# A spectral mixer with a gated layer: the sequence transform by a prime-factor map

## The chip, the cores and the metric

One core of a Trainium2 chip runs the whole kernel. The metric is device time in microseconds (us) of one execution; a kernel's time is the median of its runs.

## What is computed

The input `x` (4 x 3008 x 256) goes through a two-dimensional DFT over sequence and width, of which the real part is kept; each of the 12032 tokens then goes through two dense layers with SiLU between.

```python
X = np.fft.fft(x, axis=1)          # 3008 points
X = np.fft.fft(X, axis=2).real     # 256 points
h = X.reshape(12032, 256) @ w_in   # 256 x 2048
g = h * (1.0 / (1.0 + np.exp(-h)))
out = g @ w_out                    # 2048 x 256
```

## The kernel before

**The transform.** 3008 = 47 x 64. The sequence is read as 47 rows of 64; a 47-point transform over the rows, twiddle factors, then a 64-point transform. Before the first, the width is folded: the two halves of each row of 256 are added and subtracted (`fold_chunk`, L312), since the result is real and only sums and differences are needed. The 256-point transform over the width is multiplied into `w_in` once at the start (`transform_weights`, L439). Of the 47 output rows `k1` only 24 are computed, the others follow by symmetry; each makes two tokens a column (plus and minus), so the 3008 tokens of a batch become 3 tiles of up to 512 columns (482, 512, 512).

**Order of the work.** A batch has 48 units, numbered `r` (16 blocks of the hidden width for each of 3 tiles). In a unit, TensorE (PE) does `layer1(r)`, 6 matmuls into one half of a ring of two PSUM halves (two 512-column banks each), and `layer2(r - 3)`, 12 matmuls into four accumulators. All these are products of split numbers: each operand has a rounded part `hi` and a remainder `lo`, and three products are summed (`split_product`, L395). VectorE (DVE) makes `h` out of the ring (`make_h`, L644: one operation to `base`, two to `h`, which frees the half), ScalarE (ACT) takes SiLU of it twice (`g`, `g_hi`, L542 and L544), and GpSimd (POOL) forms the remainder `g_lo` (`split_g`, L322). `g` has two buffers, `g_hi` and `g_lo` three.

Between units stand other jobs, in an order written out by hand (`schedule`, L55), and each takes the next half of the ring, so that with a job between them two successive units use the same half. `even` and `odd` jobs are the 64-point transform of a later tile (`dft64`, L382): 8 f32 matmuls each, with a 128 x 128 piece of `a_in` stationary and 64 columns of a table `twiddle` moving. The table differs for each `k1` and holds the twiddle factors. They stand behind units 4 and 5, 20 and 21, 38 and 39. The job `dft47` does one of 8 chunks of the next batch's 47-point transform (`dft47_chunk`, L359): 6 matmuls of 512 columns, with a 96 x 96 table stationary. In the last batch there are no `dft47` jobs and no jobs for a tile after the last.

For a chunk of the next batch, POOL folds it 5 units ahead of the job (two additions of 96 x 512), ACT rounds it 3 units ahead (`round_x`, L572), and DVE forms the remainder 2 units ahead (`rest_x`, L681). ACT copies the result out of the ring (`copy_a`, L523), it is stored to `a_scr` in device memory and comes back in another order as `a_in` (`store_a`, L195; `load_a`, L202). All transfers are issued by one queue, SP, in program order.

**The start.** For batch 0 the fold is done by DVE and the 47-point transform with f32 matmuls (`dft47_first`, L370), with no split. The weights are loaded and transformed, a row of mid-width values goes through device memory (`w_mid`, `mid_rows`), and tile 0 of batch 0 is transformed before its first unit. The column of `x` at width 128 is handled apart (`dft64_mid`, L450).

Of the kernel before, what the change touches and what calls it, by code (L numbers as in the profile page):

```python
# [26 lines left out]
P = 128  # L27
BATCH, SEQ, DIM, FF = 4, 3008, 256, 2048
N1, N2 = 47, 64
N1P = 48  # L30
# [3 lines left out]
GROUPS = 8  # L34
TILES = K1 // GROUPS
WIDTH = [ZERO_COLS + (GROUPS - 1) * N2] + [GROUPS * N2] * (TILES - 1)
# [4 lines left out]
CHUNK = 4  # L41
CHUNKS = HALF // CHUNK
ROWS1 = 2 * N1P
# [31 lines left out]

AM_SLOT, UM_FIRST_SLOT, UV_SLOT, UM_SLOT = CHUNKS, CHUNKS + 1, CHUNKS + 2, CHUNKS + 4
FIRST_SLOT = CHUNKS + 5
assert len(JOBS) % 2 == 0 and CHUNKS % 4 == 0 and UNITS % 2 == 0 and UNITS % LAG == 0


def build(nc, x, x_mid, w_in, w_out, dft47_t, twiddle_t, fold_t, out):
# [6 lines left out]
    a_scr = nc.dram_tensor("a_scr", (BATCH, 2, 2 * K1, HALF, DIM), f32, kind="Internal").ap()  # L88

    with ExitStack() as ctx:  # L90
# [6 lines left out]

        dft47 = sb("dft47", [ROWS1, ROWS1])
        dft47_hi, dft47_lo = sb("dft47_hi", [ROWS1, ROWS1], f32r), sb("dft47_lo", [ROWS1, ROWS1], f32r)
        twiddle = sb("twiddle", [P, K1, 2, N2])  # L100
# [25 lines left out]
        fold = sb("fold", [P, 2, 2, P])  # L126
        with ExitStack() as early:
            a_first = sb("a_first", [ROWS1, CHUNKS - 2, CHUNK * DIM], stack=early)
            xm = sb("xm", [N1P, BATCH, N2], stack=early)
            am = sb("am", [P, BATCH, K1], stack=early)  # L130
# [15 lines left out]
        twiddle_loaded = [sem(f"twiddle_loaded{i}") for i in range(2)]  # L146
        win_loaded, dft47_loaded = sem("win_loaded"), sem("dft47_loaded")
        wout_loaded = [sem(f"wout_loaded{i}") for i in range(2)]
        xm_loaded = sem("xm_loaded")
        x_loaded = [sem(f"x_loaded{i}") for i in range(4)]  # L150
        folded = sem("folded")
# [39 lines left out]
        def _(sp):  # L191
            def load_x(b, c):
                sp.dma_start(xin[:, c % 4], x[b, c]).then_inc(x_loaded[c % 4], 16)

            def store_a(b, c, slot, first=False):  # L195
                dst = a_scr[b].rearrange("h q (c i) d -> c (h q) (i d)", c=CHUNKS)[c]
                half, _, read, _ = slot
                sp.wait_ge(freed[half], read)
                src = a_first[:, c] if first and c < CHUNKS - 2 else a_out[:, c % 2]
                sp.dma_start(dst, src).then_inc(a_stored[c % 2], 16)  # L200

            def load_a(b, j, before=None):  # L202

                src = a_scr[b].rearrange("h (c j k) i d -> c h j i k d", c=2, k=GROUPS)
                stored = (b + 1) * (16 * CHUNKS // 2)
# [4 lines left out]
                for i in range(2 if j == 0 else 0):  # L210
                    sp.wait_ge(a_stored[i], stored)
                for c in range(2):
                    for half in range(2):
                        row = c * N2 + half * HALF
                        sp.dma_start(a_in[row:row + HALF].rearrange("p k s d -> p k (s d)"),
                                     src[c, half, j]).then_inc(a_loaded, 16)
# [23 lines left out]


            load_x(0, 0)
            sp.dma_start(dft47[:, :], dft47_t).then_inc(dft47_loaded, 16)
            for c in range(1, 4):
                load_x(0, c)
            for c in range(4, 6):
                sp.wait_ge(folded, c - 3)
                load_x(0, c)
            sp.dma_start(fold[:, :, :, :], fold_t).then_inc(fold_loaded, 16)
            sp.dma_start(win[:, 0, :], w_in[0:P, :]).then_inc(win_loaded, 16)  # L250
            for c in range(6, CHUNKS):
                sp.wait_ge(folded, c - 3)
                load_x(0, c)
            sp.dma_start(win[:, 1, :], w_in[P:2 * P, :]).then_inc(win_loaded, 16)
            sp.dma_start(xm[:, :, :], x_mid).then_inc(xm_loaded, 16)
            for c in range(CHUNKS):
                store_a(0, c, ring_slot(c), first=True)
            sp.dma_start(twiddle[:, 0:GROUPS], twiddle_t[:, 0:GROUPS]).then_inc(twiddle_loaded[0], 16)
# [5 lines left out]
            sp.dma_start(twiddle[:, GROUPS:K1], twiddle_t[:, GROUPS:K1]).then_inc(twiddle_loaded[1], 16)  # L264
# [14 lines left out]
            def batch(b, jobs, last):  # L279
                if not last:  # L280

                    sp.wait_ge(filled, b * len(JOBS) + FIRST_SLOT + LAG)
                    for c in range(4):
                        load_x(b + 1, c)
                load_a(b, 2, job_slot(jobs, ("odd", 1), b))
                if not last:
                    for c in range(4):
                        sp.wait_ge(filled, job_slot(jobs, ("dft47", c), b)[3])
                        load_x(b + 1, c + 4)
                        store_a(b + 1, c, job_slot(jobs, ("dft47", c), b))  # L290
                store_out(b, 0)
                if not last:
                    load_mid(b + 1, 0)
                    for c in range(4, CHUNKS):
                        store_a(b + 1, c, job_slot(jobs, ("dft47", c), b))
                    load_a(b + 1, 0, job_slot(jobs, ("odd", 2), b))
# [15 lines left out]
        def fold_chunk(eng, ops, b, c, before=None):  # L312
            eng.wait_ge(x_loaded[c % 4], (b * (CHUNKS // 4) + c // 4) * 16 + 16)
            if before:
                eng.wait_ge(filled, before[3])
            lo, hi = xin[:, c % 4, :, 0, :], xin[:, c % 4, :, 1, :]
            ops.tensor_tensor(xf[:, c % 2, :, 0, :], lo, hi, ALU.add)
            ops.tensor_tensor(xf[:, c % 2, :, 1, :], lo, hi, ALU.subtract).then_inc(folded, 1)  # L318

        @block.gpsimd  # L320
        def _(pool):
# [9 lines left out]

            pool.wait_ge(eo_lo_ready, 4)
# [4 lines left out]
            pool.nop().then_inc(layer2_done, SEED)  # L337
            for r in range(LAG):
                split_g(0, r)

            def batch(b, jobs):
                for at, (kind, arg) in enumerate(jobs):
                    if kind == "unit":
                        split_g(b, arg)
                        c = FOLD_AFTER.get(arg)
                        if c is not None and jobs is JOBS:

                            before = ("dft47", c - 2) if c >= 2 else JOBS[0]
                            fold_chunk(pool, nc.gpsimd, b + 1, c, job_slot(JOBS, before, b))

            pool.wait_ge(folded, CHUNKS)
# [6 lines left out]
        def _(pe):  # L358
            def dft47_chunk(b, c, half, used):  # L359

                pe.wait_ge(freed[half], used)
                for q in range(2):
                    hi = x_hi[:, c % 4, 2 * q:2 * q + 2].rearrange("p i s d -> p (i s d)")
                    lo = x_lo[:, c % 2, 2 * q:2 * q + 2].rearrange("p i s d -> p (i s d)")
                    if q == 0:
                        pe.wait_ge(x_lo_ready, (b - 1) * CHUNKS + c + 1)
                    last = split_product(ring[0:ROWS1, half, q, :], dft47_hi[:, :], dft47_lo[:, :], hi, lo)
                last.then_inc(filled, 1)

            def dft47_first(c, half, used):  # L370

                pe.wait_ge(folded, c + 1)
                if used is not None:
                    pe.wait_ge(freed[half], used)
                for q in range(2):
                    last = nc.tensor.matmul(  # L376
                        ring[0:ROWS1, half, q, :], dft47[:, :],
                        xf[:, c % 2, 2 * q:2 * q + 2].rearrange("p i s d -> p (i s d)"),
                        start=True, stop=True)
                last.then_inc(filled, 1)  # L380

            def dft64(j, parity, half, used, tile):  # L382
# [403 lines left out]
```

## Time and profile before

| | us |
|---|---|
| median of 3 runs | 908.79 (907.92 to 912.19) |
| the profiled execution, first to last instruction (its span; no other time of it is shown) | 907.4 |
| PE busy | 892.7 |
| DVE, ACT, POOL busy | 462.5, 473.8, 516.8 |
| a batch in the loop, about | 216 |

PE's records are pipelined: the duration of one (0.38 for a 482-column matmul) is longer than the distance to the next (0.22), so distances between starts are what counts. PEld is PE's loading of stationary tiles. An f32 matmul is two records, a matmul of split operands one.

### The profile page before, as it was taken

To read this page: it belongs to the slowest core of one execution; us is meant where nothing else is said; L and a number is where in the kernel's file an instruction comes from. 1 tells how busy PE (TensorE), PEld (TensorE's weight loads), DVE (VectorE), ACT (ScalarE), POOL (GpSimd) and SP (SyncE) were. 2 spreads that over 40 slices of the span, in tenths; PEclk is the share of its full clock that TensorE was granted. 3 is DMA by queue.
4 is the path that set the end of the run, shared out by engine and by line. 5 is a ranking of instruction groups with operands and counts; after the bars stand their busy time and mean duration, and the time that the engine had idled before them with its cause. 6 is when DMAs were issued, how large, how long until landed. Compare 5 with 4: busy or idle time off the path is not lost.

```text
span 907.4 us, 11782 instructions
## 1 busy us (share of the span) xinstructions
PE 892.7 (98%) x4112; PEld 735.0 (81%) x4112; DVE 462.5 (51%) x677; ACT 473.8 (52%) x512; POOL 516.8 (57%) x246
## 2 busy tenths in 40 slices
PE   7899999999999999999999999999999999999998
PEld 2578888888888888888888888888888888888886
DVE  4275554545444555555545555454544544544543
ACT  4365555555454655555454555555544445454553
POOL 0138756656456766765555775665646555555554
PEclk9889999999999999999999999999999999999999
DMA  9883140113206122014203423011420310100101
GB/s 277 256 213 72 46 124 1 36 49 91 47 1 165 46 70 90 18 35 122 47 1 88 100 58 118 7 36 35 105 47 0 84 22 1 44 1 1 47 1 47
DMA packets 33981, 60.12 MB, mean 66 GB/s; under 512 B 5065, under 2 KB 22013, under 8 KB 33537
## 3 DMA queue, kind: packets, MB, share of 16 engines
q1 hardware_dynamic: 33922, 59.34, 23.9%
q8 instruction: 37, 0.61, 0.3%
q14 instruction: 22, 0.18, 0.1%
HBM read 34.37 MB, written 24.95 MB: 65 GB/s over the span
## 4 chain that ended last, share of the span: by engine, by line
PE 95%; DMA 3%; DVE 1%; issue 0%; ACT 0%; SPq 0%; DVEq 0%
PE acc L433 19%; PE acc L427 19%; PE acc L429 19%; PE ring L396 11%; PE ring L397 11%; PE ring L398 11%; PE ring L391 5%; DMA xin<-x_dev 1%; PE ring L376 1%; DMA a_scr<-a_out 1%; DMA a_in<-a_scr 1%; PE ring L459 0%; DVE wo_lo L637 0%; DVE base L652 0%; DVE xf L318 0%
## 5 line engine op out<-in xcount | busy, mean ns | idle before, releaser
L327 POOL TENSOR_TENSOR g_lo<-g,g_hi 128x1024 fp32r<-128x1024 f32 (+1 forms) x192 | 453.8, 2364 | 351.4 <-ACT g_hi L544 351.4
L542 ACT ACTIVATE g<-h 128x1024 f32<-128x1024 f32 (+1 forms) x192 | 200.5, 1044 | 381.0 <-DVE h L657 380.8
L652 DVE SCALAR_TENSOR_TENSOR base<-u_mid,e_mid,ring 128x512 f32<-128x512 f32 (+1 forms) x192 | 141.4, 736 | 320.3 <-PE ring L398 310.9
L433 PE MATMUL acc<-g_lo,wo_hi 128*128 128x512 f32 (+1 forms) x768 | 297.5, 387 | 0.0
L429 PE MATMUL acc<-g_hi,wo_lo 128*128 128x512 f32 (+1 forms) x768 | 297.1, 387 | 0.0
L427 PE MATMUL acc<-g_hi,wo_hi 128*128 128x512 f32 (+1 forms) x768 | 297.0, 387 | 0.0
L544 ACT ACTIVATE g_hi<-h 128x1024 fp32r<-128x1024 f32 (+1 forms) x192 | 197.1, 1026 | 0.0
L433 PEld LDWEIGHTS acc<-g_lo,wo_hi 128*128 128x128 f32 x768 | 144.7, 188 | 28.2
L429 PEld LDWEIGHTS acc<-g_hi,wo_lo 128*128 128x128 f32 x768 | 144.3, 188 | 28.2
L427 PEld LDWEIGHTS acc<-g_hi,wo_hi 128*128 128x128 f32 x768 | 144.3, 188 | 27.9
L656 DVE TENSOR_TENSOR h<-base,ring 128x512 f32<-128x512 f32 (+1 forms) x192 | 130.0, 677 | 19.3
L657 DVE TENSOR_TENSOR h<-base,ring 128x512 f32<-128x512 f32 (+1 forms) x192 | 128.6, 670 | 0.0
L396 PE MATMUL ring<-uv_hi,e_hi 128*128 128x512 f32 (+1 forms) x192 | 77.6, 404 | 0.1
L397 PE MATMUL ring<-uv_hi,e_lo 128*128 128x512 f32 (+1 forms) x192 | 74.6, 388 | 0.0
L397 PE MATMUL ring<-uv_hi,o_lo 128*128 128x512 f32 (+1 forms) x192 | 74.4, 388 | 0.0
L398 PE MATMUL ring<-uv_lo,e_hi 128*128 128x512 f32 (+1 forms) x192 | 74.4, 388 | 0.0
L396 PE MATMUL ring<-uv_hi,o_hi 128*128 128x512 f32 (+1 forms) x192 | 74.4, 388 | 0.0
L398 PE MATMUL ring<-uv_lo,o_hi 128*128 128x512 f32 (+1 forms) x192 | 74.0, 385 | 0.0
L391 PEld LDWEIGHTS ring<-twiddle,a_in 128*128 128x128 f32 x384 | 48.6, 200 | 7.1 <-DMA a_in<-a_scr 4.8
L637 DVE TENSOR_TENSOR uv_lo<-ring,uv_hi 128x512 fp32r<-128x512 f32 (+1 forms) x24 | 16.3, 681 | 71.7 <-ACT uv_hi L533 71.7
L391 PE MATMUL ring<-twiddle,a_in 128*128 128x64 f32 (+1 forms) x384 | 48.0, 281 | 4.3 <-DMA a_in<-a_scr 3.9
L396 PEld LDWEIGHTS ring<-uv_hi,e_hi 128*128 128x128 f32 x192 | 36.2, 189 | 8.2 <-issue 0.7
(50 smaller groups left out, 547.4 us busy)
## 6 DMA issues: line engine op xcount, KB each, us to landing
xin<-x_dev SPq DMA_DIRECT2D x32, 384.0 KB, 5.8
a_in<-a_scr SPq DMA_DIRECT2D x48, 256.0 KB, 4.9
a_scr<-a_out SPq DMA_DIRECT2D x26, 384.0 KB, 3.5
out_t<-out_sb SPq DMA_DIRECT2D x32, 256.0 KB, 3.9
out_t<-out_sb SPq DMA_DIRECT2D x16, 241.0 KB, 2.8
a_scr<-a_first SPq DMA_DIRECT2D x6, 384.0 KB, 9.4
win<-w_in SPq DMA_DIRECT2D x2, 1024.0 KB, 8.4
wout<-w_out SPq DMA_DIRECT2D x2, 1024.0 KB, 7.4
```

What stands on the lines that cost most here:

```text
L327: nc.gpsimd.tensor_tensor(g_lo[r % LAG][:, :, 0:WIDTH[j]], g[:, r % 2, :, 0:WIDTH[j]], g_hi[r % LAG][:, :, 0:WIDTH[j]].bitcast(f32), ALU.s ...
L391: last = nc.tensor.matmul(ring[:, half, 0, at:at + n], a_in[:, q, parity, :], twiddle[:, k1, parity, 0:n], start=True, stop=True)
L396: nc.tensor.matmul(dst, w_hi, v_hi, start=start, stop=False)
L397: nc.tensor.matmul(dst, w_lo, v_hi, start=False, stop=False)
L398: return nc.tensor.matmul(dst, w_hi, v_lo, start=False, stop=stop)
L427: nc.tensor.matmul(acc[:, a, 0:WIDTH[j]], wo_hi[:, f, w], g_hi[r % LAG][:, s, 0:WIDTH[j]], start=f == 0, stop=False)
L429: nc.tensor.matmul(acc[:, a, 0:WIDTH[j]], wo_lo[:, f, w], g_hi[r % LAG][:, s, 0:WIDTH[j]], start=False, stop=False)
L433: last = nc.tensor.matmul(acc[:, a, 0:WIDTH[j]], wo_hi[:, f, w], g_lo[r % LAG][:, s, 0:WIDTH[j]], start=False, stop=f == FB - 1)
L542: nc.scalar.activation(g[:, r % 2, :, 0:WIDTH[j]], h[:, r % 2, :, 0:WIDTH[j]], ACT.Silu)
L544: nc.scalar.activation(g_hi[r % LAG][:, :, 0:WIDTH[j]], h[:, r % 2, :, 0:WIDTH[j]], ACT.Silu).then_inc(g_hi_ready, 1)
L652: nc.vector.scalar_tensor_tensor(base[:, r % 2, w], u_mid[j][:, :], e_mid[:, f:f + 1], ring[:, half, 0, w], ALU.mult, ALU.add).then_inc(ba ...
L656: nc.vector.tensor_tensor(h[:, r % 2, 0, w], base[:, r % 2, w], ring[:, half, 1, w], ALU.add)
```

## The change

The row and column of the two-dimensional index are chosen by a prime-factor map: `points(n1, n2) = (64 n1 + 47 n2) mod 3008`. With it no twiddle factors stand between the 47- and the 64-point transform, so the 64-point table is one for all `k1`.

- The width, `n1` and `n2` are all folded by additions ahead of the 47-point transform: `sum_x` (one addition of 96 x 512 elements), then `even_odd_x` and `corner_x` (two additions each, of 96 x 256). There are 8 slots of `x` in a batch, as large as the chunks before (the first has 120 rows, the others 96). In the loop POOL does these three in the units 4 + 3c, 5 + 3c and 6 + 3c of slot c; ACT's `round_x` and DVE's `rest_x` both follow unit 7 + 3c, on 4 x 128 columns.
- The 47-point transform of a batch is 4 jobs (`dft47_part`) of 6 matmuls of 512 columns, with 96 or 120 rows, behind units 18, 19, 30 and 31.
- The 64-point transform has two `k1` in a stationary 128 x 128 tile: 4 f32 matmuls of 128 columns for a job (`dft64_tile`).
- `a_scr` is half as large; `a` is stored in 4 parts a batch and loaded with 4 transfers of 128 KB a tile.
- At the start, `dft47_first` has 8 f32 matmuls of 128 columns a slot, `fold_chunk` gives way to `sum_x` and `even_odd_x` on DVE; `win` comes in four parts, spread among the stores of `a`; `twiddle` (1.5 MB) is replaced by `dft64` (128 KB).

```diff
-DFT47_AFTER = [8, 11, 14, 17, 23, 26, 29, 32]
-FOLD_AFTER = {r - 5: c for c, r in enumerate(DFT47_AFTER)}
-ROUND_AFTER = {r - 3: c for c, r in enumerate(DFT47_AFTER)}
-REST_AFTER = {r - 2: c for c, r in enumerate(DFT47_AFTER)}
+SUM_AFTER = {4 + 3 * c: c for c in range(SLOTS)}
+EVEN_ODD_AFTER = {r + 1: c for r, c in SUM_AFTER.items()}
+CORNER_AFTER = {r + 2: c for r, c in SUM_AFTER.items()}
+ROUND_AFTER = {r + 3: c for r, c in SUM_AFTER.items()}
+REST_AFTER = {r + 3: c for r, c in SUM_AFTER.items()}
+DFT47_AFTER = [18, 19, 30, 31]
...
             def load_x(b, c):
-                sp.dma_start(xin[:, c % 4], x[b, c]).then_inc(x_loaded[c % 4], 16)
+                if not isinstance(b, int) or b or c >= XBUF:
+                    sp.wait_ge(xs_ready, b * SLOTS + c - XBUF + 1)
+                n = ROWS0 if c == 0 else ROWS1
+                sp.dma_start(xin[0:n, c % XBUF], x[b, c, 0:n]).then_inc(x_loaded[c % XBUF], 16)
...
+            load_win(0)
+            store_a_first(0)
+            sp.dma_start(dft64[:, :, :], dft64_t).then_inc(dft64_loaded, 16)
+            load_win(1)
+            store_a_first(2)
+            load_win(2)
+            store_a_first(4)
+            load_win(3)
+            store_a_first(6)
             load_a(0, 0)
...
+        def sum_x(eng, ops, b, c):
+            n = rows(c)
+            eng.wait_ge(x_loaded[c % XBUF], (b * (SLOTS // XBUF) + c // XBUF) * 16 + 16)
+            ops.tensor_tensor(xs[0:n, c % 2], xin[0:n, c % XBUF, :, 0, :], xin[0:n, c % XBUF, :, 1, :],
+                              ALU.add).then_inc(xs_ready, 1)
+        def even_odd_x(eng, ops, b, c):
+            n = rows(c)
+            eng.wait_ge(xs_ready, b * SLOTS + c + 1)
+            ops.tensor_tensor(xeo[0:n, c % 2, 0], xs[0:n, c % 2, 0:2], xs[0:n, c % 2, 2:4], ALU.add)
+            ops.tensor_tensor(xeo[0:n, c % 2, 1], xs[0:n, c % 2, 0:2], xs[0:n, c % 2, 2:4],
+                              ALU.subtract).then_inc(xeo_ready, 1)
...
+            def corner_x(b, c):
+                n = rows(c)
+                pool.wait_ge(xeo_ready, b * SLOTS + c + 1)
+                pool.wait_ge(x_lo_ready, (b - 1) * SLOTS + c - 1 + 2)
+                lo, hi = xeo[0:n, c % 2, :, 0, :], xeo[0:n, c % 2, :, 1, :]
+                nc.gpsimd.tensor_tensor(xc[0:n, c % 2, 0:2], lo, hi, ALU.add)
+                nc.gpsimd.tensor_tensor(xc[0:n, c % 2, 2:4], lo, hi, ALU.subtract).then_inc(xc_ready, 1)
...
+            def dft47_part(b, q, half, used):
+                part, kind = q // 2, q % 2
+                n = rows(part * SLOTS // 2)
                 pe.wait_ge(freed[half], used)
+                pe.wait_ge(x_lo_ready, (b - 1) * SLOTS + part * (SLOTS // 2) + SLOTS // 2 + 2)
+                for s in range(2):
+                    at = kind * 2 + s
+                    last = split_product(ring[0:ROWS1, half, s, :], dft47_hi[0:n, at], dft47_lo[0:n, at],
+                                         x_hi[0:n, at].rearrange("p i d -> p (i d)"),
+                                         x_lo[0:n, at].rearrange("p i d -> p (i d)"))
...
-                for q in range(GROUPS):
-                    k1 = GROUPS * (j % TILES) + q
-                    n = ZERO_COLS if k1 == 0 else N2
-                    at = q * N2 - (N2 - ZERO_COLS if j % TILES == 0 and q else 0)
-                    last = nc.tensor.matmul(ring[:, half, 0, at:at + n], a_in[:, q, parity, :],
-                                            twiddle[:, k1, parity, 0:n], start=True, stop=True)
+                for i in range(PAIRS):
+                    at, n = pair_columns(j % TILES, i)
+                    last = nc.tensor.matmul(ring[:, half, 0, at:at + n], a_in[:, i, parity, :],
+                                            dft64[:, parity, P - n:P], start=True, stop=True)
...
             def round_x(b, c):
-                act.wait_ge(folded, b * CHUNKS + c + 1)
...
+                n = rows(c)
+                act.wait_ge(xc_ready, (b - 1) * SLOTS + c + 1)
+                if c >= SLOTS // 2:
+                    act.wait_ge(filled, job_slot(JOBS, ("dft47", 1), b - 1)[3])
+                nc.scalar.activation(x_hi[0:n, :, c % (SLOTS // 2), :], xc[0:n, c % 2],
+                                     ACT.Copy).then_inc(x_hi_ready, 1)
...
             def rest_x(b, c):
...
+                dve.wait_ge(x_hi_ready, (b - 1) * SLOTS + c + 1)
+                at = c % (SLOTS // 2)
+                rest(x_lo[0:n, :, at, :], xc[0:n, c % 2], x_hi[0:n, :, at, :]).then_inc(x_lo_ready, 1)
```

## Rows read from the trace of the kernel before

**Rows 1.** The page, parts 1 and 2: busy time; granted clock in 40 slices

```profile
PE 892.7 (98%) x4112; PEld 735.0 (81%) x4112; DVE 462.5 (51%) x677; ACT 473.8 (52%) x512; POOL 516.8 (57%) x246
...
PEclk9889999999999999999999999999999999999999
```

**Rows 2.** The page, part 4: the chain that ended last, by line

```profile
PE acc L433 19%; PE acc L427 19%; PE acc L429 19%; PE ring L396 11%; PE ring L397 11%; PE ring L398 11%; PE ring L391 5%; DMA xin<-x_dev 1%; PE ring L376 1%; DMA a_scr<-a_out 1%; DMA a_in<-a_scr 1%; PE ring L459 0%; DVE wo_lo L637 0%; DVE base L652 0%; DVE xf L318 0%
```

**Rows 3.** Table by stretch: stretch, length, busy PE, PEld, DVE, ACT, POOL, clock, DMA

```profile
66.00:282.50 216.50, 216.39 (x1010) 181.23 (x1010) 112.86 (x166) 118.20 (x126) 133.31 (x66) 1.00 0.23 60
282.50:498.70 216.20, 216.20 (x1011) 181.03 (x1009) 112.87 (x165) 116.29 (x124) 133.26 (x65) 1.00 0.23 62
```

**Rows 4.** Timeline of PE, first matmul of five units (start, duration)

```profile
298.04 0.38 PE L396 MATMUL ring<-uv_hi,e_hi 128*128 128x482 f32 x1
...
303.37 0.39 PE L396 MATMUL ring<-uv_hi,e_hi 128*128 128x482 f32 x1
...
307.33 0.38 PE L396 MATMUL ring<-uv_hi,e_hi 128*128 128x482 f32 x1
...
386.36 0.39 PE L396 MATMUL ring<-uv_hi,e_hi 128*128 128x512 f32 x1
...
390.44 0.39 PE L396 MATMUL ring<-uv_hi,e_hi 128*128 128x512 f32 x1
```

**Rows 5.** Chain of work in order of time: one `dft64` job

```profile
498.77 1.73 PE ring L391 x16
```

**Rows 6.** Timeline of PE's weight loads in `dft47_first`, 512-column records

```profile
10.29 0.16 PEld L376 LDWEIGHTS ring<-xf,dft 96*96 96x96 f32 x1 [0.27 <-issue]
10.71 0.16 PEld L376 LDWEIGHTS ring<-xf,dft 96*96 96x96 f32 x1 [0.27 <-DVE xf L318]
```

**Rows 7.** Timeline of POOL in the loop

```profile
132.95 2.40 POOL L327 TENSOR_TENSOR g_lo<-g,g_hi 128x1024 fp32r<-128x1024 f32 x1 [2.99 <-ACT g_hi L544]
135.31 1.30 POOL L317 TENSOR_TENSOR xf<-xin 96x512 f32<-96x512 f32 x1
136.57 1.29 POOL L318 TENSOR_TENSOR xf<-xin 96x512 f32<-96x512 f32 x1
```

**Rows 8.** Timelines of DVE, ACT and POOL: one unit from `make_h` to `g_lo`

```profile
123.20 0.75 DVE L652 SCALAR_TENSOR_TENSOR base<-u_mid,e_mid,ring 128x512 f32<-128x512 f32 x1 [1.75 <-PE ring L398]
...
125.47 1.06 ACT L542 ACTIVATE g<-h 128x1024 f32<-128x1024 f32 x1 [1.90 <-DVE h L657]
...
127.56 2.40 POOL L327 TENSOR_TENSOR g_lo<-g,g_hi 128x1024 fp32r<-128x1024 f32 x1 [1.51 <-ACT g_hi L544]
```

**Rows 9.** Groups by line and shape: 512-column operations on DVE and ACT

```profile
L637 DVE TENSOR_TENSOR uv_lo<-ring,uv_hi 128x512 fp32r<-128x512 f32 x16 | 11.1, 691 | 45.4 <-ACT uv_hi L533 45.4
...
L533 ACT ACTIVATE uv_hi<-ring 128x512 fp32r<-128x512 f32 x16 | 9.3, 581 | 1.6 <-PE ring L391 1.6
```

**Rows 10.** The page, part 6: transfers, KB each, us to landing

```profile
xin<-x_dev SPq DMA_DIRECT2D x32, 384.0 KB, 5.8
a_in<-a_scr SPq DMA_DIRECT2D x48, 256.0 KB, 4.9
a_scr<-a_out SPq DMA_DIRECT2D x26, 384.0 KB, 3.5
```

**Rows 11.** Timeline of the start: SP's issue, PE and DVE

```profile
31.45 1.82 SPq L215 DMA_DIRECT2D a_in<-a_scr  x4
...
39.51 6.19 PE L391 MATMUL ring<-twiddle,a_in 128*128 128x34 f32 x32 [3.94 <-DMA a_in<-a_scr]
...
45.63 3.58 PE L459 MATMUL ring<-twiddle,am 128*4 128x64 f32 x32
...
51.56 0.72 DVE L652 SCALAR_TENSOR_TENSOR base<-u_mid,e_mid,ring 128x482 f32<-128x482 f32 x1 [4.56 <-PE ring L398]
```

**Rows 12.** Table by stretch, as rows 3, of the start

```profile
40.00:45.00 5.00, 5.00 (x28) 5.00 (x28) 0.66 (x1) 0.57 (x1) 0.00 (x0) 0.55 0.80 151
...
55.00:60.00 5.00, 4.92 (x20) 3.41 (x19) 4.93 (x8) 4.45 (x6) 2.71 (x2) 1.00 0.94 229
```

More of the change, by code:

```diff
@@ L29 @@
 N1, N2 = 47, 64
-N1P = 48
 HALF = N2 // 2
@@ L40 @@
 UNITS = TILES * FB
-CHUNK = 4
-CHUNKS = HALF // CHUNK
-ROWS1 = 2 * N1P
+GROUPS, SLOTS = 4, 8
+ROWS1 = K1 * GROUPS
+ROWS0 = ROWS1 + K1
+XBUF = 4
 LAG = 3
@@ L286, in batch @@
                 if not last:
[L287 to L290, printed above, removed]
+                    for c in range(4, SLOTS):
+                        load_x(b + 1, c)
+                    for q in range(2):
+                        store_a(b + 1, q, job_slot(jobs, ("dft47", q), b))
                 store_out(b, 0)
@@ L341, in batch @@
             def batch(b, jobs):
-                for at, (kind, arg) in enumerate(jobs):
+                for kind, arg in jobs:
                     if kind == "unit":
                         split_g(b, arg)
[L345 to L351, printed above, removed]
+                        if jobs is JOBS and arg in SUM_AFTER:
+                            sum_x(pool, nc.gpsimd, b + 1, SUM_AFTER[arg])
+                        if jobs is JOBS and arg in EVEN_ODD_AFTER:
+                            even_odd_x(pool, nc.gpsimd, b + 1, EVEN_ODD_AFTER[arg])
+                        if jobs is JOBS and arg in CORNER_AFTER:
+                            corner_x(b + 1, CORNER_AFTER[arg])
+            pool.wait_ge(filled, SLOTS)
             with pool.Fori(0, BATCH - 1) as b:
@@ L358, in _ @@
         def _(pe):
-            def dft47_chunk(b, c, half, used):
+            def dft47_part(b, q, half, used):
+                part, kind = q // 2, q % 2
+                n = rows(part * SLOTS // 2)
                 pe.wait_ge(freed[half], used)
[L362 to L367, printed above, removed]
+                pe.wait_ge(x_lo_ready, (b - 1) * SLOTS + part * (SLOTS // 2) + SLOTS // 2 + 2)
[4 more added lines that the diff above has]
+                                         x_lo[0:n, at].rearrange("p i d -> p (i d)"))
@@ L368, in dft47_chunk @@
                 last.then_inc(filled, 1)
             def dft47_first(c, half, used):
-                pe.wait_ge(folded, c + 1)
+                n = rows(c)
+                pe.wait_ge(xeo_ready, c + 1)
                 if used is not None:
                     pe.wait_ge(freed[half], used)
[L375 to L379, printed above, removed]
@@ L380, in dft47_first @@
-                last.then_inc(filled, 1)
-            def dft64(j, parity, half, used, tile):
+                for kind in range(2):
+                    for s in range(2):
+                        at = kind * 2 + s
+                        dst = ring[0:ROWS1, half, 0, at * P:at * P + P]
+                        nc.tensor.matmul(dst, dft47[0:n, at], xeo[0:n, c % 2, s, 0], start=True, stop=False)
+                        last = nc.tensor.matmul(dst, dft47[0:n, at + 2 * kind], xeo[0:n, c % 2, s, 1],
+                                                start=False, stop=True)
@@ L384, in dft64, with pair_columns, dft64_tile @@
+                last.then_inc(filled, 1)
+            def pair_columns(j, i):
+                n = ZERO_PAIR if i == j == 0 else P
+                at = i * P - (P - ZERO_PAIR if j == 0 and i else 0)
+                return at, n
+            def dft64_tile(j, parity, half, used, tile):
                 if parity == 0:
@@ L448, in transform_weights, with dft47_mid @@
                     last.then_inc(eo_done, 1)
+            def dft47_mid(slot):
+                half, used, _, _ = ring_slot(slot)
+                pe.wait_ge(freed[half], used)
+                pe.wait_ge(mid47_loaded, 16)
+                pe.wait_ge(xm_folded, 1)
+                for h1 in range(2):
+                    for kind in range(2):
+                        row = h1 * N2 + kind * HALF
+                        for b in range(BATCH):
+                            w = slice(b * K1 // 2, (b + 1) * K1 // 2)
+                            last = nc.tensor.matmul(ring[row:row + HALF, half, 0, w], xm_eo[:, kind, b, :],
+                                                    mid47[:, kind, h1, :], start=True, stop=True)
+                last.then_inc(filled, 1)
             def dft64_mid(slot, tiles):
```

292 lines of the change are left out of this document (164 added, 128 removed).

## The prediction

> **What bounds the kernel now.** I read the page first. TensorE (PE) is busy for 98% of the span at full granted clock in all slices but a few at the start [rows 1]. The chain that ended last is PE for nearly all of its length, and by far the most of it lies in the six product lines of the two dense layers (L396 to L398, L427 to L433), which the change leaves alone; L391, the 64-point transform, has 5% [rows 2]. Then the table by stretch: in a stretch of one batch PE is busy for all of it, while VectorE (DVE), ScalarE (ACT) and GpSimd (POOL) are busy for little more than half [rows 3]. So inside the loop each PE instruction that goes is time that goes, as long as the other engines keep up. Only the first 66 us are different: there PE waits for loads.
>
> **Sum base.** The rows come from one execution with a span of 907.4 us; the median of the timed runs, 908.8, lies 1.4 above it. I take the same 1.4 after the change. One measurement of this kernel can tell about 0.5% (4.5 us) from no change.
>
> **Part 1, the 47-point transform in the loop.** Unit starts on PE are 3.96 us apart where no job stands between and 5.33 where a transform chunk does [rows 4]; the chunk (6 matmuls) costs 1.37 us, all of it on the path. The change has 4 such jobs in a batch in place of 8, each again 6 matmuls of 512 columns: 12 fewer in three batches, 12 x 1.37: **-16.4 us**. The halved copies and roundings on ACT and DVE gain nothing by themselves: those engines are not the bound.
>
> **Part 2, the 64-point transform.** A job is 8 f32 matmuls of 64 columns, 16 records, and takes 1.73 us: 0.108 a record [rows 5]. A record with 512 columns takes 0.43 (two weight loads start 0.43 apart, with the loads wholly covered) [rows 6], so 64 columns stream in 0.054 and 128 in 0.107. So today something other than streaming takes half: the load of the 128-column stationary tile. After the change there are 8 records of 128 columns. If load and stream overlap (load at most 0.108, stream 0.107) the job takes 8 x 0.108 = 0.87 and gains 0.86. If they take turns (load 0.108 - 0.054 = 0.054) it takes 8 x 0.161 = 1.29 and gains 0.44. I take the first, since the 512-column records show covered loads. 22 jobs lie behind the start (3 batches x 6, and 4 in the last): **-19.0 us**, bound -9.7.
>
> **Part 3, what GpSimd gets.** Before, POOL folds a chunk with two 96x512 additions; now a slot needs one 96x512 sum and four 96x256 additions, in three consecutive units. POOL's split of one unit takes 2.36 (start to start), a 96x512 addition 1.26 [rows 7]. No 96x256 addition is in the trace. Its bounds are half of 1.26 and, if nothing shrinks, 1.26; a line through the two sizes has 0.16 fixed and gives 0.71, the row of 512 being nearest. A pair costs p = 1.42 (1.26 to 2.5). Load alone fits: 3 x 2.36 + 1.26 + 2 x 1.42 = 11.2 us in three units of 4.08 [rows 4]. The trouble is a **new ring of waits**. ACT's rounding of a slot and DVE's remainder now follow the same unit (before, one unit later on DVE). DVE stands at the remainder until ACT has done both passes of this unit, and behind it is queued the next unit's `make_h`, on which ACT and then POOL wait, whose `corner_x` of the next slot is what ACT's next rounding waits for. From the start of `make_h` to POOL's start is 4.36 us [rows 8]; a 512-column rounding is 0.58 and a remainder 0.69 [rows 9]. The ring: 0.58 + 0.69 + 4.36 + 2.36 + p + 2.36 + p = 13.2 us, against three units of PE, 12.24. So each slot puts DVE later by about 0.95. The first comes late by 4.28 (`make_h` and ACT) + 1.27 - 4.08 = 1.5, and 0.5 more from the two jobs after units 4 and 5: 2.0. At unit 17, three slots on, 2.0 + 3 x 0.95 = 4.9. Between plain units there is room for layer 2 and one unit less `make_h`, 2.72 + 4.08 - 2.2 = 4.6: hardly a stall. But where a job stands between two units, these use the same half of the PSUM ring, and the room is 2.72 + 1.4 - 2.2 = 1.9. Units 18 to 21 each have a job behind them. `make_h` of 18 is late by 4.9 + 2.2 - 4.08 = 3.0, so PE stalls 1.1 there; going through 20 and 21 in the same way (copies of accumulators and `a` stand ahead of ACT's silu) I get 1.2 more. The two jobs after 30 and 31 meet a DVE that is again late: 1.4. **3.7 us a batch, +11 in three**; with the short p about 1 a batch, with a pair of 1.6 about 5.5: bounds +3 and +16.
>
> Other new waits I cost at nothing. SP waits for the sum four slots earlier before each load of x; behind it are the stores of `a` after unit 18, and the last such sum is at unit 13. `corner_x` waits for a remainder two slots back, three units old. The stores (half as many) and loads of `a` (half the size) lie beside PE with six units to spare.
>
> **Part 4, the start.** Everything goes through one queue. Issued before `a_in` today: x 3072 KB, `a` 3072 [rows 10], weights 2048, tables and the rest 852: 9044 KB in 31.45 us [rows 11]. After: x 3168, `a` 1536, weights 2048, tables 768: 7520 KB, so 26.2 us at the same rate, -5.3. `a_in` then landed after 8 us with 1 MB of table in the queue beside its own 1 MB; with 0.5 MB and no table about 4, so -9. After that PE needs 6.19 and 3.58 us [rows 11], at a granted clock of 0.55, so mostly the lower of its two levels, 1.2 GHz [rows 12], after some 4 us of waiting; the first is halved, -3. Against this, the fourth part of the weights now comes late, and PE has some 6 us of weight transforms behind it, which ends the gain at about 10 to 12. DVE's first `make_h` was at 51.56; from there to 66 DVE is the bound (4.93 of 5 us busy) [rows 12], with the same work after. I take **-10 us**, bounds -5 (the bytes alone) and -13.
>
> **Sum:** 908.8 - 16.4 - 19.0 + 11 - 10 = **874 us**.
>
> **Rivals.** (a) No stall: the DVE lateness stays inside its room, because a pair is near 1.26 and the jobs' time lets DVE catch up. 908.8 - 45.4 = 863. For it: POOL's load alone fits. Against: the ring exceeds three units even at p = 1.26 (12.9). (b) Load and stream take turns: 9.3 back from part 2; the first transform, now 128 records of 128 columns in place of 32 of 512, gets longer by some 5 us, about 4 of them felt: 887. Against: rows 6; for: 0.108 is just the sum of two equal halves. The Trainium skill, "TensorE: Matmul & The Clock Gate", Part 3, "The mechanism", says that a weight load overlaps a running matmul only where the row group differs; that is this case. With its load time for 128 columns (107 ns, "LDWEIGHTS") a record would be 214 ns and part 2 would gain nothing; but today's records would then be 160, and they take 108. (c) Slower: small GpSimd additions cost as much as large ones and `corner_x`, which reads pieces with gaps, a little more, p = 2.7. Place: the ring, at 15.75 us against 12.24. Seven gaps of 3.5 and the first 2.0 give 26.5, less 4.6 of room and 4.7 of jobs in that stretch: 17 a batch, 51 in all: 908.8 - 45.4 + 51 = 914. It decides from a pair of about 2.55. Rows 7 speak against it (a 1024-column operation costs nearly twice a 512-column one).
>
> **How the numbers follow.** Forecast 0.62 (its own range 865 to 884), (a) 0.18, (b) 0.15, (c) 0.05. The range 860 to 892 takes in (a) and (b). Faster: all but (c) and a little of (b), 0.90; (c) is shared out between no change and slower, 0.05 each.
>
> **What would show it.** Unit starts 4.08 apart, with a transform job still at 1.37; L391's successor at 8 records in about 0.87 (1.29 shows b, 1.73 the rule). POOL's 96x256 additions near 0.71. DVE's remainder waiting on ACT for 2 to 4 us and PE waiting on `h` or `a_out` around units 18 to 21 and 30 to 31 (none shows a; much of it in every unit shows c). First `make_h` at about 41. It is wrong if PE waits in places that I did not name, or if the start does not move.

## The result and the profile after

The kernel with the change takes **923.84 us** (923.15 to 925.05, 4 runs) against 908.36 (906.98 to 912.19): ratio 1.0177, 95% interval 1.015 to 1.0203. It is slower by 15.5 us, where 874 was forecast. The profiled execution took 923.15, with a span of 921.0.

First the page of the kernel after, parts 1 and 4 (to be read against [rows 1, 2]):

```profile
PE 879.1 (95%) x3936; PEld 713.3 (77%) x3936; DVE 483.8 (53%) x685; ACT 450.1 (49%) x500; POOL 566.4 (61%) x321
...
PE 71%; issue 13%; POOL 7%; DVE 5%; ACT 1%; DMA 1%; POOLq 0%; DVEq 0%; SPq 0%; ACTq 0%
```

PE has fewer matmuls and is busy for 13.6 us less, but it now stands idle for 41.9 us of the span (921.0 - 879.1) where it stood for 14.7, and the chain that ended last is PE for only 71% of its length. The rest goes through POOL, DVE and "issue". Who waits, in the chain of waits (us in total, times, longest):

```profile
DVE x_lo L713 <- ACT x_hi L651: 119.9, 24, 6.3
...
ACT x_hi L651 <- POOL xc L377: 50.1, 21, 3.1
PE ring L460 <- DVE h L733: 30.0, 24, 2.1
```

All 24 remainders wait on ACT, ACT's rounding waits on POOL, and PE waits on `h`. These are the links of the ring that the prediction names, but its size is another, and so are its places. PE's longest waits in batch 1 are these, before units 13, 16, 21 and 28:

```profile
315.96 0.49 PE L460 MATMUL ring<-uv_hi,e_hi 128*128 128x482 f32 x1 [1.17 <-DVE h L733]
...
330.21 0.47 PE L460 MATMUL ring<-uv_hi,e_hi 128*128 128x512 f32 x1 [2.12 <-DVE h L733]
...
359.22 0.50 PE L460 MATMUL ring<-uv_hi,e_hi 128*128 128x512 f32 x1 [1.75 <-DVE h L733]
...
391.97 0.51 PE L460 MATMUL ring<-uv_hi,e_hi 128*128 128x512 f32 x1 [1.88 <-DVE h L733]
```

Only the third stands behind a job. Before units 13, 16 and 28 no job stands, and there the prediction saw "hardly a stall". Against a run without the stall (`e2_rest`, below), the distances from unit start to unit start are longer by 45.1 us in the three batches: 21.8 of them at the units that the prediction named (18 to 21, 30 and 31), and 23.3 elsewhere, nearly all behind units 12, 15, 16, 27 and 28.

Next the parts that were forecast. PE's timeline of the start and of two units in the last batch (which has no ring), then DVE's first `make_h`, and one `dft64` job from the chain in order of time:

```profile
39.16 0.48 PE L460 MATMUL ring<-uv_hi,e_hi 128*128 128x482 f32 x1
...
828.84 0.40 PE L460 MATMUL ring<-uv_hi,e_hi 128*128 128x512 f32 x1
...
833.04 0.40 PE L460 MATMUL ring<-uv_hi,e_hi 128*128 128x512 f32 x1
```

The first unit of the kernel before, for comparison:

```profile
49.14 0.77 PE L396 MATMUL ring<-uv_hi,e_hi 128*128 128x482 f32 x1
```

```profile
41.27 0.72 DVE L728 SCALAR_TENSOR_TENSOR base<-u_mid,e_mid,ring 128x482 f32<-128x482 f32 x1 [3.12 <-DMA u_mid<-mid_rows]
```

```profile
363.68 0.89 PE ring L455 x8
```

The first unit starts at 39.16 on PE, which was 49.14, and the first `make_h` at 41.27, which was 51.56 [rows 11]. A `dft64` job takes 0.89 where it took 1.73 [rows 5]. A `dft47` job stays at 1.38 (read from `e2_rest` below, where no stall hides it: two unit starts with one between them are 5.58 apart, without 4.20). But that 4.20 is new: the 512-column unit took 4.08 before [rows 4], and nothing in the change touches its 18 matmuls. This holds in the last batch too, where no slot of `x` is worked on.

The groups by shape of POOL's new additions, and all remainders of the kernel after and of the kernel before by tile (ns least/median/most):

```profile
L354 POOL TENSOR_TENSOR xeo<-xs 96x256 f32<-96x256 f32 x12 | 8.8, 736 | 0.0
...
L347 POOL TENSOR_TENSOR xs<-xin 96x512 f32<-96x512 f32 x12 | 20.8, 1731 | 0.0
```

```profile
L713 DVE TENSOR_TENSOR x_lo<-xc,x_hi x24: 2067/2166/2477, 74.2 to 624.8; 120x512 fp32r<-120x512 f32 x12, 96x512 fp32r<-96x512 f32 x12
```

```profile
L637 DVE TENSOR_TENSOR x_lo<-xf,x_hi x24: 1214/1215/1216, 79.3 to 619.7; 96x1024 fp32r<-96x1024 f32 x24
```

The 256-column addition is 0.74, as forecast. But the remainder of 512 columns takes 2.17, nearly twice what the one of 1024 columns took before, and three times the 0.69 of the forecast. POOL's sum of 512 takes 1.73, where an addition of that size took 1.30 [rows 7]. One turn of the ring in the timelines of DVE, ACT and POOL shows why:

```profile
311.86 2.08 DVE L713 TENSOR_TENSOR x_lo<-xc,x_hi 120x512 fp32r<-120x512 f32 x1 [5.50 <-ACT x_hi L651]
313.86 0.70 DVE L728 SCALAR_TENSOR_TENSOR base<-u_mid,e_mid,ring 128x482 f32<-128x482 f32 x1
...
311.20 0.63 ACT L651 ACTIVATE x_hi<-xc 120x512 fp32r<-120x512 f32 x1 [2.82 <-POOL xc L377]
...
316.02 1.01 ACT L615 ACTIVATE g<-h 128x964 f32<-128x964 f32 x1 [4.20 <-DVE h L733]
...
309.71 0.75 POOL L376 TENSOR_TENSOR xc<-xeo 120x256 f32<-120x256 f32 x1
310.40 0.76 POOL L377 TENSOR_TENSOR xc<-xeo 120x256 f32<-120x256 f32 x1
311.10 2.29 POOL L365 TENSOR_TENSOR g_lo<-g,g_hi 128x964 fp32r<-128x964 f32 x1
313.34 1.74 POOL L347 TENSOR_TENSOR xs<-xin 120x512 f32<-120x512 f32 x1
318.01 2.30 POOL L365 TENSOR_TENSOR g_lo<-g,g_hi 128x964 fp32r<-128x964 f32 x1 [2.93 <-ACT g_hi L617]
...
323.87 0.76 POOL L376 TENSOR_TENSOR xc<-xeo 120x256 f32<-120x256 f32 x1
```

POOL goes from `corner_x` straight on to the split of a unit that lies ready. ACT rounds the slot in 0.63, and so DVE's remainder always starts while that split runs. It ends at 313.94, that is 0.55 after the split ended at 313.39; in all 24 cases it ends 0.54 to 0.55 after a split. The sum that follows on POOL is longer by 0.44, while the remainder has 0.60 to go. The two engines hold each other up. Only the remainder's delay counts in the ring: behind the sum POOL has 2.93 us to wait for ACT. From one `corner_x` to the next it is 14.16 us (309.71 to 323.87), where PE needs 3 x 3.96 for three units.

Last, PE's clock: the table by stretch (stretch, length, PE busy, granted clock, DMA), around the wait at 390:

```profile
390.00:392.00 2.00, 0.12 (x2) 1.00 0.00 0
392.00:394.00 2.00, 2.00 (x6) 0.58 0.00 0
394.00:396.00 2.00, 2.00 (x7) 0.57 0.00 0
396.00:398.00 2.00, 2.00 (x10) 1.00 0.00 0
```

PE waits for 1.88 us up to 391.97; then the granted clock is at the lower level (1.2 GHz) for about 3.4 us (0.42 and 0.43 are missing in two stretches of 2 us, at half speed), and half of that time is lost. The record of the clock has six such stretches in the three batches, each behind a wait of 1.88 to 2.12 us: 10.2 us lost in all. Four other waits of 1.88 to 2.13 us had none behind them; what tells them apart is open. So the stall costs more than PE's idle time shows.

### The profile page after: what moved, and what is told of

Same layout as the page of the kernel before. It is cut to its first block, busy times and chain, and to the rows that moved or that the text cites. A ratio compares the mean times of both kernels' runs of the same rounds, so it can differ in the third digit from the quotient of the medians.

```text
span 921.0 us, 11470 instructions
## 1 busy us (share of the span) xinstructions
PE 879.1 (95%) x3936; PEld 713.3 (77%) x3936; DVE 483.8 (53%) x685; ACT 450.1 (49%) x500; POOL 566.4 (61%) x321
## 4 chain that ended last, share of the span: by engine, by line
PE 71%; issue 13%; POOL 7%; DVE 5%; ACT 1%; DMA 1%; POOLq 0%; DVEq 0%; SPq 0%; ACTq 0%
PE acc L491 15%; PE acc L497 15%; PE acc L493 14%; PE ring L460 8%; PE ring L462 7%; PE ring L461 7%; DVE base L728 2%; DVE h L733 2%; PE ring L455 2%; POOL xc L377 2%; POOL xc L376 1%; POOL g_lo L365 1%; ACT x_hi L651 1%; POOL xeo L354 1%; POOL xeo L355 1%
## 5 line engine op out<-in xcount | busy, mean ns | idle before, releaser
L491 PE MATMUL acc<-g_hi,wo_hi 128*128 128x512 f32 (+1 forms) x768 | 302.9, 394 | 0.0
L713 DVE TENSOR_TENSOR x_lo<-xc,x_hi 120x512 fp32r<-120x512 f32 (+1 forms) x24 | 52.4, 2184 | 119.9 <-ACT x_hi L651 119.9
L460 PE MATMUL ring<-uv_hi,e_hi 128*128 128x512 f32 (+1 forms) x192 | 81.0, 422 | 23.2 <-DVE h L733 22.8
L460 PE MATMUL ring<-uv_hi,o_hi 128*128 128x512 f32 (+1 forms) x192 | 76.6, 399 | 0.0
L462 PE MATMUL ring<-uv_lo,e_hi 128*128 128x512 f32 (+1 forms) x192 | 76.4, 398 | 0.0
L713 DVE TENSOR_TENSOR uv_lo<-ring,uv_hi 128x512 fp32r<-128x512 f32 (+1 forms) x24 | 16.4, 681 | 57.1 <-ACT uv_hi L606 57.1
L462 PEld LDWEIGHTS ring<-uv_lo,o_hi 128*128 128x128 f32 x192 | 37.0, 193 | 8.3
```

The costliest lines, as they stand in the source:

```text
L460: nc.tensor.matmul(dst, w_hi, v_hi, start=start, stop=False)
L462: return nc.tensor.matmul(dst, w_hi, v_lo, start=False, stop=stop)
L491: nc.tensor.matmul(acc[:, a, 0:WIDTH[j]], wo_hi[:, f, w], g_hi[r % LAG][:, s, 0:WIDTH[j]], start=f == 0, stop=False)
```

## The experiments

Two things were to be settled: where the extra 34 us of stall come from, and why each 512-column unit is 0.12 us longer (128 units, 15.4 us). The theories, under the letters of the expectations: **A**, the start addresses of the buffers make the longer units; **B**, the ring of waits makes the stall; **C**, the remainder is long because it meets POOL's split; in the second set **D**, the ring without that delay is as small as the prediction had it, and the delay makes the rest; **E**, against D, DVE's wait itself is what costs. Each ratio is against the kernel before, run in the same round (medians 906.57 to 909.15).

### First set: undo each by itself

`e2_rest`, the kernel after with the remainder one unit later, as far behind the rounding as before:

```diff
-REST_AFTER = {r + 3: c for r, c in SUM_AFTER.items()}
+REST_AFTER = {r + 4: c for r, c in SUM_AFTER.items()}
```

> The changed kernel with DVE's remainder one unit later than ACT's rounding (8 + 3c in place of 7 + 3c). Theory B (the ring through DVE's wait paces units 12 to 31): DVE no longer waits for this unit's SiLU and rounding, the PE waits on h at units 12 to 31 go (about 13 us a batch, 40 in all): 882 to 888. Rival (GpSimd's work itself, 11.8 us of three units, is the bound): 910 or more. Theory C (the remainder takes 2.1 us because GpSimd's split holds it up, not by itself): its shortest instances fall to about 0.6 us where GpSimd does not run.

Measured: 878.78 (877.86 to 879.08), ratio 0.9691 [0.967, 0.9713]. One line gives back 45 us, more than the 36 to 42 expected. The page and the remainders:

```profile
PE 863.5 (99%) x3936; PEld 708.7 (81%) x3936; DVE 464.0 (53%) x685; ACT 449.2 (51%) x500; POOL 566.2 (65%) x321
```

```profile
L713 DVE TENSOR_TENSOR x_lo<-xc,x_hi x24: 908/1070/2094, 73.9 to 581.4; 120x512 fp32r<-120x512 f32 x12, 96x512 fp32r<-96x512 f32 x12
```

PE is idle for 12.2 us of 875.7 instead of 41.9, and busy for 15.6 less, 10.2 of which are the clock's. DVE waits on ACT for no remainder any more. The remainders still meet POOL, more briefly (median 1.07), but no wait hangs on it. B is shown. C is shown in part: all 24 again end 0.54 to 0.55 behind the end of a POOL operation, but since each meets one, the shortest is still 0.91.

`e1_align`, the kernel after with `u_mid[0]` (1928 bytes a partition, so no multiple of 64) behind all other buffers:

```diff
-u_mid = [sb(f"u_mid{j}", [P, WIDTH[j]]) for j in range(TILES)]
+u_mid = [None] + [sb(f"u_mid{j}", [P, WIDTH[j]]) for j in range(1, TILES)]
...
+u_mid[0] = sb("u_mid0", [P, WIDTH[0]])
```

> The changed kernel with one buffer (u_mid0) moved behind all others, so that the 512-column moving operands of the dense layers start at a multiple of 64 bytes again, as they did before, and not 32 past one. Theory A (a 512-column matmul costs 0.007 us more when its moving operand starts 32 bytes past such a multiple): units of 512 columns go from 4.20 back to 4.08 us; the stretch of units 12 to 31 stays paced by the ring of waits, so only about 84 units profit in full: 9 to 15 us less than 923.8, so 909 to 915. Rival (the longer units come from something else that the change brought): 4.20 stays, 923 to 925.

Measured: 922.81 (922.27 to 923.32), ratio 1.0178 [1.0155, 1.0201]; the 512-column units still 4.20. So A, as a matter of a multiple of 64, fell.

`e3_both`, the two edits together:

> Both edits. If A and B are independent: 923.8 less 40 for the ring less 15.4 for 128 units of 0.12: 866 to 871, the sum that the prediction had without its stall, 863, but for a few us. Rival (shorter units make GpSimd the bound, with 11.8 us of work in three units of 11.9): 878 or more.

Measured: 877.86, ratio 0.9682 [0.966, 0.9704]. A miss by some 7 us at least, since the placement of `e1_align` gains nothing.

`e4_shift`, the kernel before with 32 unused bytes ahead of `u_mid`; no instruction differs:

```diff
+sb("pad", [P, 8])
```

> The kernel before with nothing but 32 unused bytes ahead of the buffers, so that its 512-column moving operands start 32 bytes past a multiple of 64. Theory A: its 128 units of 512 columns take 4.20 in place of 4.08, and its transform chunks, which stand at 32 past in both, do not change: 908.4 + 15.4 = 922 to 925. Rival (the start address does not matter): 907 to 910.

Measured: 922.61 (920.15 to 924.62), ratio 1.0165 [1.0135, 1.0194]. PE's unit starts, here and in the same last batch of `e11_both_shift` (below):

```profile
831.15 0.39 PE L397 MATMUL ring<-uv_hi,e_hi 128*128 128x512 f32 x1
...
835.35 0.39 PE L397 MATMUL ring<-uv_hi,e_hi 128*128 128x512 f32 x1
```

```profile
823.62 0.39 PE L397 MATMUL ring<-uv_hi,e_hi 128*128 128x512 f32 x1
...
827.70 0.39 PE L397 MATMUL ring<-uv_hi,e_hi 128*128 128x512 f32 x1
```

Placement alone makes the kernel before as slow as the kernel after: 4.20 for a unit, 16 us in all. So an address does matter; which property of it was open.

### Second set: which property of the address, and is it the wait alone

`e5_align128`: `e2_rest` with `u_mid[0]` and `e_mid` both at the end, so that the moving operands start at multiples of 128.

```diff
-e_mid = sb("e_mid", [P, FB])
...
+u_mid[0] = sb("u_mid0", [P, WIDTH[0]])
+e_mid = sb("e_mid", [P, FB])
```

> e2_rest with u_mid0 and the 64 bytes of e_mid behind all other buffers, so that the 512-column moving operands start at a multiple of 128 bytes, as they did in the kernel before (in e1_align and e3_both they stood 64 past one). Theory A, mended (what counts is a multiple of 128, not of 64): units of 512 columns take 4.08 again, 128 x 0.12 less than e2_rest: 862 to 865. Rival (the start address is not what makes them longer here): 4.20 and 877 to 879, as e2_rest and e3_both.

Measured: 876.47 (876.01 to 876.69), ratio 0.9649 [0.9621, 0.9677]; units 4.17 to 4.19. The mended theory (a multiple of 128) fell too.

`e6_shift128` and `e7_shift64`: as `e4_shift`, with 128 and with 64 bytes.

```diff
+sb("pad", [P, 32])
```

```diff
+sb("pad", [P, 16])
```

> The kernel before with 128 unused bytes ahead of the buffers, so that the 512-column moving operands stand at a multiple of 128 but not of 256. Theory A, mended: 4.08 a unit and no change, 905 to 910. Rival (a multiple of 256 is needed): 4.20 and about 922.

> The kernel before with 64 unused bytes ahead of the buffers: a multiple of 64, but not of 128. Theory A, mended: 4.20 a unit of 512 columns, as in e4_shift, 920 to 924. Rival (a multiple of 64 is enough, and e1_align failed for another reason): 4.08 and 905 to 910.

Measured, one run each: 923.0 (units 4.18 to 4.19) and 915.82 (units 4.12). 128 bytes cost more than 64, which no alignment of the moving operand by itself explains.

`e8_wait_only`: `e2_rest` with DVE waiting on the rounding where the kernel after does, but doing the remainder one unit later.

```diff
+if arg in ROUND_AFTER and jobs is JOBS:
+    dve.wait_ge(x_hi_ready, b * SLOTS + ROUND_AFTER[arg] + 1)
```

> The changed kernel with the remainder moved one unit later, as in e2_rest, but with DVE still waiting at the old place, after unit 7 + 3c, for ACT's rounding. The ring of waits is then whole but for the remainder itself. Theory D (the ring alone is what the prediction had, about 12.5 us against three units of 11.9 to 12.6, and it is the remainder held up by GpSimd's split, 2.1 us in place of 0.6, that makes it 14.2 and more): PE waits of at most 2 us a batch, 879 to 886. Rival E (the wait itself is what costs, whatever stands behind it): 900 or more.

Measured: 880.51 (880.36 to 880.7), ratio 0.9694 [0.9666, 0.9722]. The wait without the work in its place costs 1.7 us of the 45, about as much as the kernel before differs between rounds. E fell. Here the remainder no longer starts inside a split; 21 of the 24 meet POOL's sum, and the last of each batch meets nothing. The tile's line, and the last of batch 1 on DVE, with the split before it on POOL:

```profile
L713 DVE TENSOR_TENSOR x_lo<-xc,x_hi x24: 681/1270/1585, 77.4 to 585.6; 120x512 fp32r<-120x512 f32 x12, 96x512 fp32r<-96x512 f32 x12
...
376.92 0.68 DVE L713 TENSOR_TENSOR x_lo<-xc,x_hi 96x512 fp32r<-96x512 f32 x1
...
374.00 2.43 POOL L365 TENSOR_TENSOR g_lo<-g,g_hi 128x1024 fp32r<-128x1024 f32 x1
```

The three that meet nothing take 0.68; the 21 others end 0.54 to 0.55 behind the sum. This completes C: alone the remainder costs 0.68.

### Third set: distance between the operands

The starts, worked out from the sizes of the buffers in their order, suggested another property: the distance, modulo 512 bytes, from the stationary operands (`e`, `o`, `wo`) to the 512-column moving ones (`uv`, `g`). It is 0 in the kernel before and 96 in the kernel after. The traces hold no addresses; the working takes each buffer to start at the next multiple of 32 bytes, and the distances below rest on that.

`e9_layout`: the kernel after with that distance 0 and no instruction changed. `e10_rest_layout`: the same with the remainder one unit later.

```diff
+uv_hi = [[sb(f"uv_hi0{s}", [P, WIDTH[0]], f32r) for s in range(2)]]
+uv_lo = [[sb(f"uv_lo0{s}", [P, WIDTH[0]], f32r) for s in range(2)]]
 e_hi, e_lo = sb("e_hi", [P, FF], f32r), sb("e_lo", [P, FF], f32r)
...
-e_mid = sb("e_mid", [P, FB])
...
+u_mid[0] = sb("u_mid0", [P, WIDTH[0]])
+e_mid = sb("e_mid", [P, FB])
```

> The changed kernel with no other edit than the places of buffers: the dense layers' stationary operands (e, o, wo) and their 512-column moving operands (uv, g) start at the same address modulo 512 bytes, as they do in the kernel before; in all runs so far with longer units they did not (0: 4.08 us a unit, 64: 4.12, 128: 4.19, 32, 96 and 192: 4.20). Theory A, second mending (the distance of the two starts modulo 512 sets the price): 4.08 a unit outside the stretch that the ring paces, 909 to 916. Rival (the time has another cause in this kernel): 4.17 to 4.20 and 921 to 925.

> e9_layout with the remainder one unit later, as in e2_rest. Theory A, second mending, with theory B: e2_rest less 128 units of 0.12: 862 to 865. Rival (no effect of the distance here): 876 to 879.

`e11_both_shift`: the kernel before with 128 bytes ahead of the stationary operands, so that both move and the distance stays 0.

```diff
+sb("pad", [P, 32])
 e_hi, e_lo = sb("e_hi", [P, FF], f32r), sb("e_lo", [P, FF], f32r)
```

> The kernel before with 128 unused bytes ahead of the dense layers' stationary operands, which move them and the moving operands alike: the distance stays 0, and every start address is that of e6_shift128 for the moving ones. Theory A, second mending: 4.08 a unit, no change, 905 to 910. Rival (the moving operand's own address counts): 4.19 and 920 to 924, as e6_shift128.

Measured: `e9_layout` 913.75 (912.72 to 915.2), ratio 1.0058 [1.004, 1.0076]; `e10_rest_layout` **864.35** (863.07 to 864.9), ratio 0.9514 [0.9493, 0.9535]; `e11_both_shift` 909.81 (906.27 to 912.25), ratio 1.0006 [0.9987, 1.0025]. The units are 4.08 in all three (PE's starts of `e11_both_shift` stand above). The page and two starts of `e10_rest_layout`:

```profile
PE 848.9 (99%) x3936; PEld 707.1 (82%) x3936; DVE 466.0 (54%) x685; ACT 449.3 (52%) x500; POOL 565.6 (66%) x321
```

```profile
771.30 0.39 PE L462 MATMUL ring<-uv_hi,e_hi 128*128 128x512 f32 x1
775.38 0.39 PE L462 MATMUL ring<-uv_hi,e_hi 128*128 128x512 f32 x1
```

It beats both kernels: PE waits on `h` for 1.1 us in all of the loop and is idle for 12.0 us of the span (860.9), mostly at the start. Over all kernels the unit goes by the distance (64 and `e6_shift128` are from one run each):

| distance, bytes mod 512 | us per 512-column unit | kernels |
|---|---|---|
| 0 | 4.08 | before, `e9_layout`, `e10_rest_layout`, `e11_both_shift` |
| 64 | 4.12 | `e7_shift64` |
| 128 | 4.17 to 4.19 | `e5_align128`, `e6_shift128` |
| 32, 96, 192 | 4.20 | `e4_shift`; after, `e2_rest`, `e8_wait_only`, `e12_unheld`; `e1_align`, `e3_both` |

Only 512-column matmuls show it: units of 482 columns take 3.95 to 3.96 in the kernels before and after alike, though the second layer's operands move by the same 96 there.

`e9_layout` also says who sets the pace in the stall: its first and last remainders of batch 1 start at 295.3 and 399.9, and those of the kernel after at 297.7 and 402.4: about 14.95 us a slot in both. Shorter units change nothing there; the ring goes at its own pace. So with short units the ring costs more, 49.4 us (913.75 - 864.35). In `e2_rest` a slot takes 12.9, PE's pace.

### Fourth: the forecast ring, without the holding up

`e12_unheld`: `e8_wait_only` with one addition of an SBUF and a PSUM operand in DVE's order where the kernel after has the remainder. Its result is overwritten; the remainder itself follows one unit later.

```diff
+if late:
+    dve.wait_ge(g_hi_ready, n - 2 + 1 + SEED)
+    nc.vector.tensor_tensor(h[:, r % 2, 0, w], u_mid[j][:, w], ring[:, half, 1, w], ALU.add)
...
+late = jobs is JOBS and arg - 1 in ROUND_AFTER
+if late:
+    dve.wait_ge(x_hi_ready, b * SLOTS + ROUND_AFTER[arg - 1] + 1)
+make_h(b, arg, half, fill, late)
```

> e8_wait_only with an addition put where the remainder stood in the ring, between DVE's wait for the rounding and the next unit's work. It is as long as the remainder was taken to be (0.69 us), but reads one operand from PSUM and so isn't held up by GpSimd; its result is overwritten. This is the ring as the prediction had it: 13.2 us against three units of 11.9 to 12.6. If its arithmetic held, and only the length of the remainder was wrong: 878.8 + 11 = 887 to 892. Rival (the arithmetic made too much of the ring, and all of the stall comes from the holding up): 880 to 884.

Measured: 888.85 (888.52 to 889.2), ratio 0.9803 [0.9777, 0.9828]: 10.1 above `e2_rest`. Timeline of DVE and POOL:

```profile
286.10 0.66 DVE L730 TENSOR_TENSOR h<-u_mid,ring 128x482 f32<-128x482 f32 x1 [3.39 <-ACT x_hi L651]
...
298.92 0.66 DVE L730 TENSOR_TENSOR h<-u_mid,ring 128x482 f32<-128x482 f32 x1 [4.34 <-ACT x_hi L651]
...
285.19 2.27 POOL L365 TENSOR_TENSOR g_lo<-g,g_hi 128x964 fp32r<-128x964 f32 x1
287.40 1.30 POOL L347 TENSOR_TENSOR xs<-xin 120x512 f32<-120x512 f32 x1
```

The addition runs in the middle of POOL's split (285.19 to 287.46) and takes 0.66; all 24 lie wholly inside a split and take 0.66 to 0.69. POOL's sum takes 1.30. The ring's period is 12.82 us, against 14.16 with the real remainder. With units of 512 columns it is 13.30 (starts at 142.49, 155.79 and 169.09); the prediction had 13.2. Against `e2_rest` the distances between unit starts are longer by 10.2 us in the three batches, 9.6 of them at units 18 to 21, 30 and 31, where the prediction had put the stall.

## Why the prediction was wrong, step by step

| step | forecast, us | measured, us |
|---|---|---|
| 1, `dft47`, 12 jobs fewer | -16.4 | 12 x 1.38 = -16.6 |
| 2, `dft64`, 22 jobs | -19.0 | 22 x (1.73 - 0.89) = -18.5 |
| 3, the ring's stall | +11 | +45.1 (923.84 - 878.78) |
| 4, the start | -10 | 39.16 against 49.14 on PE: -10.0 |
| placement of the buffers | not in the sum | +15.4 (128 x 0.12) |
| sum on 908.4 | 874 (on 908.8) | 923.8 |

**Parts 1, 2 and 4 were right**, each within 0.5 us. Rival (b), load and stream in turn, is out: 0.89 for 8 records is 0.111 each, not 0.161. The Trainium skill, "TensorE: Matmul & The Clock Gate", Part 3, "The mechanism", lets a load overlap a running matmul only where the row group differs, and in another sentence also where it goes to a background weight buffer; by the first alone the job would take 1.71 (an estimate), with which the trace disagrees.

**The first step that failed** is in part 3: the ring's term "a remainder 0.69 [rows 9]", taken as if nothing could hold it up. As the price of the operation alone it is good: 0.68 in the three cases of `e8_wait_only` that met no POOL operation. That was partly luck, since rows 9 are of `uv_lo`, which reads one operand from PSUM, and `x_lo` reads both from SBUF. This difference is what counts: in the new order `x_lo` always starts while POOL's split runs, is held until the split ends, and took 2.17. A turn of the ring took 14.16, and 12.82 with an addition in its place that is not held; the operations' own times (2.08 against 0.66) account for the difference. That puts in another 35 us (923.84 - 888.85), part of it as clock.

The rest of part 3 stood: the engines, POOL's pair (0.71 forecast, 0.70 from start to start) and, in `e12_unheld`, the ring of 13.2 and its places; there an operation of the forecast price costs +10.1, against +11. In the kernel after, the longer ring also used up the room between plain units, and PE waited before units 13, 16 and 28: the prediction's own sign of being wrong, waits "in places that I did not name". The kernel before could hardly have warned. Its own `x_lo` of 1024 columns took 1214 to 1216 ns all 24 times; only two of them began within a split, 0.05 us before its end.

**The second** is a term that was missing: "the six product lines, which the change leaves alone". Their instructions are untouched, but smaller buffers ahead of them moved the start of the moving operands against the stationary ones from distance 0 to 96, which is 15.4 us. No row of the kernel before could show it.

Without both faults the parts leave 908.4 - 45.1 = 863, and `e10_rest_layout` measured 864.35: rival (a)'s time, though it was right only for another place of the remainder. Rival (c), slower at 914, came nearest in time by a wrong cause: small POOL additions are not dear. That a stall could be far above +16 was left out of the range because the bounds were taken on POOL's pair alone, and the other terms of the ring counted as known.

What stays open: why a distance of 32 to 192 bytes costs 0.002 to 0.007 us a matmul, and what distances of 256 and more do. None was tried, so the modulus could as well be 256.

## What to carry to other kernels

Price an operation that moves next to another engine's work by a row with the same kinds of operands (both in SBUF, or one in PSUM), taken beside the same work, and look at what the other engine does at the moment where it will start. Where a change closes a ring of waits, each link's price is an unknown of the ring with bounds of its own; moving one link a unit later can be worth more than the whole change. After any change of buffer sizes, compare the spacing of untouched matmuls: if it moved, try the old placement before anything else.

## What the runs showed of the hardware

- A DVE addition or subtraction with both inputs in SBUF and a POOL operation of that kind exclude each other. The remainder took 0.68 us alone and 2.07 to 2.48 where it started inside a split, and ended 0.54 to 0.55 behind the POOL operation in all 69 cases of the kernel after, `e2_rest` and `e8_wait_only` that met one. POOL's sum took 1.73 in place of 1.30. With one input in PSUM DVE was not held (0.66 to 0.69, 24 times inside a split). The Trainium skill, "SBUF — State Buffer", "SBUF: two separate sides", says that the two engines share a pair of ports as an exclusive lock, held by whichever starts first for the whole instruction; these ends agree.
- The price of a 512-column split-product matmul depends on the distance of the start addresses of its two operands, as worked out from the buffers' sizes: 0.2267 us at 0, 0.2333 at 32, 96 or 192 bytes (4.08 and 4.20 over 18). The start of either alone does not set it: `e6_shift128` and `e11_both_shift` have the moving operands at the same start and differ (4.19 and 4.08), and `e6_shift128` has the stationary ones where the kernel before has them.
- In the kernel after, PE's granted clock fell to its lower level for about 3.4 us behind six waits of 1.88 to 2.12 us, and did not behind four others of that length. It did not fall in the loop of `e2_rest`, `e10_rest_layout` and `e12_unheld`, where no wait of PE in the loop was longer than 1.2 us.
